# The first MLP block multiplied before its tokens' scale is known, with other orders of work and transfers

### What does this kernel compute?

```python
# q, k, v: (4, 8, 576, 64); s: (4, 8, 576); all weights 512x1536 or 1536x512, float32
scores = scale * np.matmul(q, k.transpose(0, 1, 3, 2))
bias = -(cum[:, :, :, None] - cum[:, :, None, :])          # cum: running sum of max(s, 0)
scores = np.where(causal, -1e9, scores + np.minimum(bias, 0.0))
attn = softmax(scores)                                     # denominator + 1e-9
x = (attn @ v).transpose(0, 2, 1, 3).reshape(2304, 512)
# first MLP
rms = np.sqrt(np.mean(x * x, axis=-1, keepdims=True) + 1e-06)
xn = x / rms * rms_g
g = xn @ w_gate
x = ((g / (1 + np.exp(-g))) * (xn @ w_val)) @ w_out
# second MLP: the same with weights of its own and no rms
g = x @ w2_gate
out = ((g / (1 + np.exp(-g))) * (x @ w2_val)) @ w2_out
```

### Which lines change?

Block 0 is no longer scaled before its products. `X0` takes the copied attention output times `rms_g`, and splits it (ACT makes the high part, DVE the low one). The sum of squares (`R2`), the root, and the reciprocal in four parts (`RV2`) are pieces among the first gate and val pieces. `ng` multiplies the gate columns by the scale on the way out of PSUM, `ns` multiplies the gate factor by the scale again for the val columns, and `nu` makes the product with val. The 16 attention pieces that stood among the preparation of block 0 now go into the weave of block 0, and the first weight split (`W0`) stands 34 pieces earlier. `load_tail(1)` is issued earlier. In the last down phase before the Winograd stage the raw buffers are taken in another order, so that another transfer is the first into the fourth buffer, the low parts of two `wo` tiles move from DVE to POOL, and one `WS` piece stands one step later. `XW` pieces stand 4 instead of 7 pieces apart.

```diff
@@ -127,14 +127,14 @@
-        if t < STAGE1:
+        if t == 1:
             pieces = [("R", t, 0, 0), ("RV", t, 0, 0)] + [("X", t, 0, c) for c in range(KT + 2)]
             return [pieces[n:n + 2] for n in range(0, len(pieces), 2)]
         xw = [[("XW", t, n, 0)] for n in range(8)]
         xn = [("XN", t, h, c) for h, c in HALF_ROWS]
         if t == STAGE1:
             weights = [[(x, t * MLPS, n, 0)] for x, n in (("WA", 0), ("WS", 0), ("WB", 0), ("WA", 1), ("WS", 1))]
-            return [[], weights[0], xw[4] + weights[1], xw[5], xw[6] + weights[2], xw[7]] + weights[3:]
+            return [[], weights[0], xw[4] + weights[1], xw[5], xw[6] + weights[2], xw[7], weights[3], [], weights[4]]
@@ -189,6 +189,16 @@
                         yield kind, ph, j, h
+                        if ph == 0:
+                            later = {"G": (), "g": ("ng",), "U": ("ns",), "u": ("nu",)}
+                            scale = [("RV2", 0, 0, c) for c in range(RV_PARTS)]
+                            first = {"G": [("R2", 0, 0, 0)], "g": scale[:1], "U": scale[1:2], "u": scale[2:] + [("ng", 0, 0, 0)]}
+                            second = {"G": [("ns", 0, 0, 0)], "g": [("nu", 0, 0, 0), ("ng", 0, 1, 0)]}
+                            if j:
+                                yield from (second if j == 1 else {}).get(kind, [(x, 0, j, 0) for x in later[kind]])
+                            else:
+                                yield from first[kind]
...
@@ -238,18 +250,21 @@
+    SCALE_COST = 1500
     NORM_APART, RV_PARTS = 5, 4
-    EARLY_BLOCKS, XW_APART = 4, 7
+    EARLY_BLOCKS, XW_APART = 4, 4
     att = list(attention_order())
     first = att.index(("SQ", BATCH_PAIRS - 1, 0, 0)) + 1
     order, rest = att[:first], att[first:]
     order.insert(30, ("LW", 0, 0, 0))
-    order.append(("W0", 0, 0, 0))
-    for x in itertools.chain(*prep_order(0)):
-        order += rest[:2]
-        rest = rest[2:]
-        order.append(x)
+    order.insert(len(order) - 34, ("W0", 0, 0, 0))
+    at = order.index(("S", BATCH_PAIRS - 1, 0, 0)) + 2
+    for c in range(BATCH_PAIRS - 1):
+        order.insert(at + 3 * c, ("X0", 0, 0, c))
+    order.insert(order.index(("PV0", BATCH_PAIRS - 1, 0, 0)) + 1, ("X0", 0, 0, BATCH_PAIRS - 1))
@@ -277,7 +292,7 @@
-    first_mlp = min(place[x] for x in order if x[0] in ("R", "G"))
+    first_mlp = place["G", 0, 0, 0]
...
@@ -343,11 +358,15 @@
     RAW_RING, RAW_MORE = 3, 4
+    RAW_NEXT, RAW_CYCLE = (0, 1, 2, 3, 1), (2, 0, 1, 3)
     raw_first4 = raw_use["gv", STEP2]
-    raw_places = [n % RAW_RING if n < raw_first4 else
-                  (RAW_RING if (n - raw_first4) % RAW_MORE == 0 else (raw_first4 + (n - raw_first4) % RAW_MORE - 1) % RAW_RING)
-                  for n in range(len(raw_order))]
+    raw_fourth = raw_use["gv", STEP2 + 1]
+    assert raw_first4 % RAW_RING == 0 and raw_fourth == raw_first4 + RAW_NEXT.index(3)
+    raw_places = [n % RAW_RING for n in range(raw_first4)] + list(RAW_NEXT)
+    raw_places += [RAW_CYCLE[n % RAW_MORE] for n in range(len(raw_order) - len(raw_places))]
...
@@ -776,7 +796,7 @@
-        WO_DVE = range((STAGE1 * MLPS - 1) * FT + 2, STAGE1 * MLPS * FT)
+        WO_DVE = range((STAGE1 * MLPS - 1) * FT + 4, STAGE1 * MLPS * FT)
@@ -857,6 +877,8 @@
             load_cum(1)
+            sp.wait_ge(z_done, 2)
+            load_tail(1)
@@ -875,7 +897,7 @@
                 elif kind == "S" and b == FULL - 1:
-                    if a + 1 < PAIRS:
+                    if a and a + 1 < PAIRS:
@@ -887,9 +909,9 @@
                         next_raw("wo", a * FT)
-                elif kind == "d" and (a, b) == (STAGE1 * MLPS - 1, 0):
+                elif kind == "d" and (a, b) == (STAGE1 * MLPS - 1, 1):
                     sp.wait_ge(ring_done, RINGS)
-                    load_raw(raw_first4)
+                    load_raw(raw_fourth)
...
@@ -1158,7 +1180,38 @@
-                elif kind == "u":
+                elif kind == "X0":
+                    dve.wait_ge(xs_hi, c + 1)
+                    nc.vector.scalar_tensor_tensor(out=xs1[:, LO, c, :], in0=x_t[:, c, 0:W], scalar=g_col[:, c:c + 1],
+                                                   in1=xs1[:, HI, c, :].bitcast(FP32), op0=ALU.mult, op1=ALU.subtract
+                                                   ).then_inc(xs_done, 1)
+                elif kind == "ng":
+                    if b == 0:
+                        dve.wait_ge(rinv2_done, RV_PARTS)
+                    if b >= U_RAW:
+                        dve.wait_ge(u_hi_done, b - U_RAW + 1)
+                        dve.wait_ge(u_lo_done, b - U_RAW + 1)
+                    dve.wait_ge(gate_ready, b + 1)
+                    apart(dve)
+                    nc.vector.tensor_tensor(u_raw(a, b), psum[:, gate_bank(a, b, c), 0:W], tok_cols(sq_sum, 0, 0), ALU.mult
+                                            ).then_inc(gn_done, 1)
+                elif kind == "ns":
+                    t = th[b % 2]
+                    dve.wait_ge(th_done, b + 1)
+                    nc.vector.scalar_tensor_tensor(out=t[:, :], in0=t[:, :], scalar=1.0, in1=u_raw(a, b), op0=ALU.add, op1=ALU.mult
+                                                   ).then_inc(gs_done, 1)
+                    dve.wait_ge(gs_done, b + 1)
+                    nc.vector.tensor_tensor(t[:, :], t[:, :], tok_cols(sq_sum, 0, 0), ALU.mult).then_inc(si_done, 1)
+                elif kind == "nu":
+                    t = th[b % 2]
+                    dve.wait_ge(val_ready, b + 1)
+                    dve.wait_ge(si_done, b + 1)
+                    apart(dve)
+                    nc.vector.scalar_tensor_tensor(out=u_raw(a, b), in0=psum[:, gate_bank(a, b, c) + 1, 0:W], scalar=0.5,
+                                                   in1=t[:, :], op0=ALU.mult, op1=ALU.mult).then_inc(u_done, 1)
+                    if b:
+                        u_lo(a, b - 1)
+                elif kind == "u" and a:
...
@@ -1384,21 +1437,19 @@
-                    if r == 0:
-                        act.wait_ge(const_made, 3)
-                    if b == 0:
-                        nc.scalar.activation(table_col[:, 2 * a:2 * a + 1], eps_col[:, :], ACT.Sqrt)
                     act.wait_ge(ss_ready, r + 1)
-                    if r == 0:
-                        apart(act)
                     x = tok_cols(sq_sum, a, b)
                     nc.scalar.activation(x, halved(psum[:, rms_bank(a, b), 0:W], a, b), ACT.Sqrt, bias=eps_col[:, :], scale=1.0 / DM
                                          ).then_inc(rms_done, 1)
                 elif kind == "RV" and b == BLOCK_HALVES[a] - 1:
 
-                    nc.scalar.activation(table_col[:, 2 * a + 1:2 * a + 2], eps_col[:, :], ACT.Tanh)
+                    nc.scalar.activation(table_col[:, :], eps_col[:, :], ACT.Tanh)
                 elif kind == "R2":
+                    if a == 0:
+                        act.wait_ge(const_made, 3)
+                        nc.scalar.activation(table_col[:, :], eps_col[:, :], ACT.Sqrt).then_inc(table_here, 1)
+                        act.wait_ge(table_here, 1)
...
@@ -1503,7 +1554,21 @@
-                elif kind == "g":
+                elif kind == "X0":
+                    if c == 0:
+                        act.wait_ge(g_loaded, 16)
+                        act.wait_ge(s_ready, unit(BATCH_PAIRS - 1, 0) + 1)
+                    ring_taken(act, ring_use["PV0", c, 0, 0])
+                    apart(act)
+                    nc.scalar.activation(xs1[:, HI, c, :], x_t[:, c, 0:W], ACT.Copy, scale=g_col[:, c:c + 1]).then_inc(xs_hi, 1)
+                elif kind == "ng":
+                    if b >= 2:
+                        act.wait_ge(u_done, b - 1)
+                    act.wait_ge(gn_done, b + 1)
+                    nc.scalar.activation(th[b % 2][:, :], u_raw(a, b), ACT.Tanh, scale=0.5).then_inc(th_done, 1)
+                    if b:
+                        u_hi(a, b - 1)
+                elif kind == "g" and a:
@@ -1651,20 +1716,21 @@
-                    pe.wait_ge(sq_added, 3 * BATCH_PAIRS)
+                    if a:
+                        pe.wait_ge(sq_added, 3 * BATCH_PAIRS)
+                    else:
+                        pe.wait_ge(sq_added, BATCH_PAIRS - 1)
+                        pe.wait_ge(sq_first, 1)
                     apart(pe)
-                    nc.tensor.matmul(psum[:, bank, 0:W], ones[:, :], tok_cols(sq_sum, a, b), start=True, stop=True).then_inc(ring_ready, 1)
+                    mm = nc.tensor.matmul(psum[:, bank, 0:W], ones[:, :], tok_cols(sq_sum, a, b), start=True, stop=a > 0)
+                    if a == 0:
+                        mm = nc.tensor.matmul(psum[:, bank, 0:W], ones[:, :], sq[:, 0:W], start=False, stop=True)
+                    mm.then_inc(ring_ready, 1)
                 elif kind == "R":
                     last = ((BLOCK_FIRST[a] + b + 1) * W - 1) // S
-                    if a == 0:
-                        pe.wait_ge(sq_added, BATCH_PAIRS - 1)
-                        pe.wait_ge(sq_first, 1)
```

(32 more changed lines are left out.)

### Where does the old version spend its time?

One profiled execution on the slowest core, in us unless ns is written; L12 is line 12 of the kernel. 1 busy time (PEld: TensorE's weight loads), 2 busy tenths in 40 slices (PEclk: granted clock), 3 DMA queues, 4 the chain that ended last, 5 costly groups with the idle time before them and its releaser, 6 DMA issues.

```text
span 1104.4 us, 19201 instructions
## 1 busy us (share of the span) xinstructions
PE 1065.5 (96%) x6150; PEld 955.4 (87%) x6150; DVE 698.8 (63%) x1342; ACT 611.6 (55%) x1315; POOL 690.2 (62%) x748
## 2 busy tenths in 40 slices
PE   6998999999999999988899999999999999999998
PEld 3566998997888888877799999999779999999986
DVE  5666642455355536868499845877877875488742
ACT  3686563655466657655455644555555655356532
POOL 2675575756566865665488682786836869268731
PEclk9998999999999999999999999999999999999999
DMA  5753554444544553413422231122321223112211
GB/s 145 183 141 104 142 147 126 109 126 128 164 129 127 147 144 87 118 58 96 125 58 77 78 97 38 58 76 79 96 96 39 77 80 94 56 39 77 77 39 58
DMA packets 183907, 108.60 MB, mean 98 GB/s; under 512 B 64832, under 2 KB 163136, under 8 KB 183808
## 3 DMA queue, kind: packets, MB, share of 16 engines
q1 hardware_dynamic: 182592, 107.07, 33.8%
q10 hardware_dynamic: 1216, 0.30, 0.1%
HBM read 102.54 MB, written 4.79 MB: 97 GB/s over the span
## 4 chain that ended last, share of the span: by engine, by line
PE 83%; DVE 8%; issue 3%; POOL 2%; ACT 2%; DMA 1%; DVEq 0%; SPq 0%; ACTq 0%; POOLq 0%
PE psum L1735 30%; PE psum L1561 21%; PE psum L1695 19%; PE psum L1632 3%; PE psum L1650 3%; PE psum L1612 2%; DVE x_t L1205 1%; PE psum L1640 1%; PE psum L1577 1%; DVE u_sp L1056 1%; DVE probs L1130 1%; PE psum L1601 1%; DVE sq_sum L1144 1%; PE psum L1618 1%; DVE b_sp L1064 1%
## 5 line engine op out<-in xcount | busy, mean ns | idle before, releaser
L1735 PE MATMUL psum<-b_sp,a_sp 128*128 128x384 f32 x2016 | 353.1, 335 | 2.6 <-ACT p L1477 1.2
L1735 PEld LDWEIGHTS psum<-b_sp,a_sp 128*128 128x128 f32 x2016 | 348.9, 188 | 6.3 <-issue 3.5
L1695 PE MATMUL psum<-xs,gv_sp 128*128 128x384 f32 x1152 | 236.1, 348 | 0.0
L1695 PEld LDWEIGHTS psum<-xs,gv_sp 128*128 128x128 f32 x1152 | 195.7, 189 | 10.0 <-issue 6.2
L933 POOL TENSOR_TENSOR wo_sp<-raw,wo_sp 128x512 fp32r<-128x512 f32 x86 | 117.6, 1371 | 106.5 <-ACT wo_sp L1332 106.4
L926 POOL TENSOR_TENSOR gv_sp<-raw,gv_sp 128x1024 fp32r<-128x1024 f32 x48 | 116.1, 2420 | 76.0 <-ACT gv_sp L1325 75.9
L1561 PE MATMUL psum<-wo_sp,u_sp 128*128 128x512 f32 x648 | 155.5, 398 | 8.1 <-DVE wo_sp L1187 6.1
L1561 PE MATMUL psum<-u_sp,wo_sp 128*128 128x384 f32 x864 | 161.1, 342 | 0.3 <-POOL wo_sp L933 0.3
L1561 PEld LDWEIGHTS psum<-wo_sp,u_sp 128*128 128x128 f32 x648 | 120.8, 188 | 40.5 <-issue 10.6
L1561 PEld LDWEIGHTS psum<-u_sp,wo_sp 128*128 128x128 f32 x864 | 150.4, 188 | 3.2 <-issue 2.5
L1056 DVE TENSOR_TENSOR u_sp<-u_raw,u_sp 128x384 fp32r<-128x384 f32 (+1 forms) x96 | 107.8, 1123 | 63.6 <-ACT u_sp L1342 62.8
(11 more groups left out here) (124 smaller groups left out, 1470.6 us busy)
## 6 DMA issues: line engine op xcount, KB each, us to landing
raw<-in_moe_w_gate SPq DMA_DIRECT2D x96, 256.0 KB, 3.0
raw<-in_moe_w_val SPq DMA_DIRECT2D x96, 256.0 KB, 3.4
raw<-in_moe_w_out SPq DMA_DIRECT2D x96, 256.0 KB, 2.9
cum_bc<-cum_scratch SPq DMA_DIRECT2D x32, 256.0 KB, 4.1
cum_tail<-cum_scratch SPq DMA_DIRECT2D x30, 144.0 KB, 3.9
k_raw<-in_k SPq DMA_DIRECT2D x32, 128.0 KB, 2.5
v_f<-in_v SPq DMA_DIRECT2D x32, 128.0 KB, 2.7
q_raw<-in_q SPq DMA_DIRECT2D x30, 128.0 KB, 2.9
```

What stands on the lines that cost most here:

```text
L1695: mm = nc.tensor.matmul(psum[:, bank, 0:W], w_sp[:, w, int(g), kt, :], x_sp[:, x, kt, c * W:(c + 1) * W], start=kt == 0 and (w, x) == PASS ...
L1735: mm = nc.tensor.matmul(psum[:, bank, 0:W], a_sp[n % GV_RING][:, w, A_PLACE[a_name], kt, :], b_sp[:, B_PLACE[b_name], x, kt, :], start=fre ...
```

### What were the times without the change?

| | before |
|---|---|
| time, median of 3 runs | 1106.2 us (1104.08 to 1107.06) |
| the profiled execution: time, span | 1106.16 us, 1104.4 us |
| PE busy | 1065.5 us (96%) |
| DVE / ACT / POOL busy | 698.8 (63%) / 611.6 (55%) / 690.2 us (62%) |
| mean granted TensorE clock | 0.992 |
| PE idle before down products whose last releaser was DVE writing `wo_sp` (line 1187) | 6.1 us |

### What happened to the run time?

New time over old: 1.0039, so close to no change.

| | before | after |
|---|---|---|
| median | 1106.4 us (9 runs, 1104.08 to 1107.89) | 1110.93 us (9 runs, 1109.14 to 1112.02) |
| ratio after to before | | 1.0039, 95% interval 1.003 to 1.0048 |
| span of the profiled execution | 1104.4 us | 1110.2 us |
| PE / DVE busy | 1065.5 / 698.8 us | 1070.5 / 723.5 us |

The account below looks back on a forecast made before the run. Where the change acts, the prediction took TensorE to be bound by operands that come late: the scale before block 0, weight transfers in the down phase. Sum: 1106.2 - 5 - 4 = about 1097 us, range 1093 to 1103.

Parts of the forecast that it names:

- Two vector operations for each of 12 gate tiles: off the path: In block 0's gate tiles: added VectorE operations, estimated 0.5 us each, cost nothing as TensorE is full and VectorE half idle.
- About 5 us back: Ahead of block 0, 80 to 100 us: about 5 us return of 4.1 us idle and 1.9 us lost to the clock.
- About 4 us: Down phase before the Winograd stage: loading into buffers free sooner returns about 4 of 6.1 us; VectorE is nearly full.
- The strongest way to end slower: Block 0: third gate tile waits for the first's banks, release estimated 10 us; 2 us stalls give about 1110; slower 0.06.

### Why was the prediction wrong?

**The main cause of the slower time.** Each of block 0's 12 gate tiles now needs two more multiplies on VectorE, one of them ahead of tanh. VectorE's busy time from 100 to 160 us rose from 34.5 us in the kernel before to 51.9 us in the changed one, and as tanh, the high parts of the weights and their low parts follow one another over ScalarE and GpSimd, its lateness reached TensorE as waits for weights. The number that shows it: with the unscaled block and the earlier weight split, and the rest as before, the kernel took 1111.04 us; with the scale's multiplies left out of the same kernel it took 1103.07 us, and TensorE's waits in the block fell from 6.4 to 0.6 us.

**"Two vector operations for each of 12 gate tiles: off the path" is the step that failed.** The size of one operation was right: reading PSUM it took 0.55 us, and I had said 0.5. Wrong was the reading that VectorE is half idle and so free. Its half was a mean; what counts is when the operation comes and who stands behind it. A multiply put between a product and its tanh lengthens a loop that runs over four engines, and operations with two SBUF operands were stretched there. The split of `u` took 2.59 us beside a GpSimd weight split that began 0.26 us before it, and 0.55 us when it met none; 7 of 11 in the first gate phase of the changed kernel took over 1 us, against 4 of 11 before. One of the added multiplies, whose operands both lie in SBUF, took 2.73 us. None of the 24 operations of that phase with one operand in PSUM and one in SBUF took over 1 us. The rule of the Trainium skill, "SBUF — State Buffer", section "Who interferes with whom", that a VectorE instruction with two SBUF inputs contends with a GpSimd instruction that reads SBUF, agrees with these rows. How the price of 8.0 us divides between the added operations' own time, the stretched ones and tanh's new wait for VectorE wasn't tried. The one-time wait for the scale itself seems small in it: the first multiply by the scale started 12.5 us after the first gate product, but between 86 and 120 us TensorE waited only 0.65 us for attention, as it also did with the multiplies left out, and 0.89 us for weights.

**"About 5 us back", from TensorE's idle time ahead of block 0 and the lower clock behind it, was about the right size for the mechanism alone.** Without the scale's multiplies, the early start with its weight split came to a ratio of 0.9968, against 1.0006 for the weight split alone: 0.38%, or 4.2 us gained. With them it lost 4.5 us. One reading behind the 5 us was loose: the two transposes that waited 1.91 us beside the 2.53 us reciprocal were released by ScalarE, in whose queue a table load of 1.28 us and a softmax step of 0.76 us stood ahead of their copy. In the changed kernel TensorE was busy 9.94 of 10 us from 80 to 90, as forecast, but its granted clock there was 0.70, so not even all of that busy time was work at full speed. The Trainium skill, "TensorE: Matmul & The Clock Gate", section "What's actually happening", has the array at 1.2 GHz after idleness and at 2.4 GHz when warm; the trace agrees in that a gap of 2.4 us was followed by 8 us at 0.50.

**Two parts had no term in my sum.** The earlier load of one pair's tail rows took away a wait of TensorE of some 3 us in the prologue, and the next pair's tail, which stood in the same queue behind six weight transfers, made one of 5.05 us. Alone it measured 1.2 us slower (ratio 1.0011, interval 1.0 to 1.0021). The earlier weight split alone measured 1.0006 (0.9993 to 1.0019), with 1.5 us lost in its trace. The tail load is shown at the edge of its interval, the weight split isn't shown to move the end by itself.

**"About 4 us" back from the down phase before the Winograd stage was mis-sized.** Alone this part of the change gave 1.8 us. Loading into buffers that are free sooner did what it should: ScalarE's waits for weight transfers in this phase fell from 8.0 us to 1.9 us with this part alone and to 0.5 us in the changed kernel, and TensorE's wait of 3.04 us went. But of 6.1 us that TensorE waited for the low parts of `wo` 3.6 us were left, in five waits of 0.25 to 1.1 us. They are put down to VectorE, which was busy 34 of the 40 us from 505 to 545 us in the changed kernel, against 30 of the 40 us from 498 to 538 us in the kernel before; that its full queue is why they stay is likely, but no run took work from it there.

**The sum by parts.** Tail load +1.2, weight split +0.7, unscaled block +4.5, down phase -1.8: 4.6 us, against 4.3 measured. The terms are from ratios of separate runs, each uncertain by 1 to 2 us, so that they agree this closely is partly luck. By medians the weight split is nearer 1.9 us and the unscaled block nearer 3 us, with the same sum.

**The strongest way to end slower, named in the prediction at 1110 us, was nearly the outcome (1110.93),** and slower was given 0.06. It said that gate tiles wait for PSUM banks whose release hangs on the scale and on VectorE's queue. It had the cause right, tiles that stall behind VectorE's queue, and the link mostly wrong: only 0.7 us of TensorE's waits were for a PSUM bank to come free, and 3.0 us were for weights whose split stood behind tanh. So its number came close partly by luck.

### What carries over to other kernels?

Before work is moved from the front of a stage into its inner loop, follow one tile through all engines and ask what each queue holds behind the new operation; the share of busy time of the engine that gets it says little. A wait that names one engine can be another's: here TensorE waited for GpSimd, GpSimd for ScalarE, and ScalarE for VectorE, and only taking the work away showed it. A change of several parts is best priced part by part, since here a gain of 1.8 us was hidden under a loss of 6.

### What did the runs show of the hardware?

- A VectorE operation of 0.55 us (128x384, two operands in SBUF) took 2.1 to 2.8 us when a GpSimd operation of 2.4 us on SBUF operands had begun just before it. Even the addition on 128x1 or 128x2 elements of the attention's denominator was stretched: in the kernel with the scale's multiplies left out five of the eleven from 84 to 170 us took 9.1 us together, where 0.16 us is its usual time.
- A later gap can cost more than an earlier start wins: with only the one pair's tail rows loaded earlier a gap of 5.05 us, which ended at 42.7 us, went with a granted clock of 0.66 over 40 to 50 us, where the kernel before had 1.00, and the 4.4 us that had been won at the first output had turned into 1.8 us lost at the third.
